# The third period of layer 3: the fourth pair's weight sums and splits at another place in the order

### What does this kernel compute?

```python
x = attention(q, k, v)                      # 2304 x 512
x = maximum(maximum(x @ w1, x @ w2), x @ w3) @ w_out      # 512 -> 768 -> 512
h = x @ moe2_w_in                           # 512 -> 2048   (layer 3)
g = where(h >= 1, h, where(h <= -1, 0, (h + 1) ** 2 / 4))
out = g @ moe2_w_out                        # 2048 -> 512   (layer 4)
```

### Which lines change?

With the periods counted from 0, pair 3's work in period 2 (the third) goes from the middle of the period to its beginning: on VectorE the four sums stand before the period's first addition, on ScalarE the high parts stand right behind the g high parts of the period before, and on GpSimd the low parts stand right behind the g low parts of the period before. Pair 2 in period 1 stays where it was; only its key in the tables is another.

```diff
--- before.py
+++ after.py
@@ -746,7 +746,9 @@
             act.activation(o_sb[:, b % QB, :], acc4[b], ACT.Copy).then_inc(act_out, 1)
 
 
-        W3_IN = {0: 2, 2: 3, 9: 4, 10: 5, 11: 6, 12: 7}
+
+        W3_FIRST = {1: 2, 2: 3}
+        W3_IN = {9: 4, 10: 5, 11: 6, 12: 7}
         W4_IN = {1: 2, 3: 3, 10: 4, 11: 5, 12: 6, 13: 7}
         Y_IN = {HALF_F * (v + (v > TURN)) - 1: v for v in range(1, len(UNIT_PAIR) - 1)}
         for g_at in range(PERIODS):
@@ -759,9 +761,9 @@
             if g_at > 0:
                 g_high(g_at - 1, 2)
                 g_high(g_at - 1, 3)
-            if g_at == 1:
+            if g_at in W3_FIRST:
                 for part in range(3):
-                    w3_parts(W3_IN[0], part)
+                    w3_parts(W3_FIRST[g_at], part)
             if ended is not None:
                 block_out(ended, 5)
             if g_at in Y_IN:
@@ -787,12 +789,12 @@
                 block_out(ends, 1)
             if g_at > 0:
                 copy(g_at, 2)
-            if g_at in W3_IN and g_at > 0:
+            if g_at in W3_IN:
                 w3_parts(W3_IN[g_at], 0)
                 w3_parts(W3_IN[g_at], 1)
             square(g_at, 1)
             g_high(g_at, 1)
-            if g_at in W3_IN and g_at > 0:
+            if g_at in W3_IN:
                 w3_parts(W3_IN[g_at], 2)
             if g_at in Y_IN:
                 y_part(Y_IN[g_at], 3)
@@ -938,7 +940,7 @@
                 dve.tensor_tensor(part_in[:, b, at:at + cols], acc4[b][:, at:at + cols], part_in[:, b, at:at + cols], ALU.add)\
                     .then_inc(dve_out, 1)
 
-        SUMS_IN = {2: 3, 9: 4, 10: 5, 11: 6, 12: 7}
+        SUMS_IN = {9: 4, 10: 5, 11: 6, 12: 7}
         Y_IN = {HALF_F * (v + (v > TURN)) - 1: v for v in range(1, len(UNIT_PAIR) - 1)}
         for g_at in range(PERIODS):
             ends = g_at // HALF_F - 1 if g_at % HALF_F == 0 and g_at // HALF_F - 1 in LEAVE[3:] else None
@@ -947,6 +949,8 @@
                 clamp(g_at - 1, 3)
                 larger(g_at - 1, 2)
                 larger(g_at - 1, 3)
+            if g_at == 2:
+                weight_sums(3)
             if g_at - 1 in Y_IN:
                 y_sum(Y_IN[g_at - 1], 3)
             if ended is not None:
@@ -1061,16 +1065,17 @@
         for m in range(PRODUCTS):
             y_part(0, m)
 
-        W3_IN = {0: 2, 2: 3, 9: 4, 10: 5, 11: 6, 12: 7}
+        W3_FIRST = {1: 2, 2: 3}
+        W3_IN = {9: 4, 10: 5, 11: 6, 12: 7}
         W4_IN = {1: 2, 3: 3, 10: 4, 11: 5, 12: 6, 13: 7}
         Y_IN = {HALF_F * (v + (v > TURN)) - 1: v for v in range(1, len(UNIT_PAIR) - 1)}
         for g_at in range(PERIODS):
             if g_at > 0:
                 g_low(g_at - 1, 2)
                 g_low(g_at - 1, 3)
-            if g_at == 1:
+            if g_at in W3_FIRST:
                 for part in range(W3_LO_PARTS):
-                    w3_part(W3_IN[0], part)
+                    w3_part(W3_FIRST[g_at], part)
             if g_at in Y_IN:
                 y_part(Y_IN[g_at], 0)
             if g_at - 1 in Y_IN:
```

### What does the profiler show before the change?

One profiled execution on the slowest core, in us unless ns is written; L12 is line 12 of the kernel. 1 busy time (PEld: TensorE's weight loads), 2 busy tenths in 40 slices (PEclk: granted clock), 3 DMA queues, 4 the chain that ended last, 5 costly groups with the idle time before them and its releaser, 6 DMA issues.

```text
span 769.9 us, 12651 instructions
## 1 busy us (share of the span) xinstructions
PE 752.1 (98%) x4680; PEld 655.0 (85%) x4680; DVE 330.5 (43%) x759; ACT 334.0 (43%) x809; POOL 312.8 (41%) x242
## 2 busy tenths in 40 slices
PE   5999999999999999999999899999999999999998
PEld 3888777777787888999999798899899899899886
DVE  3363233233223202261334663565766375367334
ACT  5662533542353120354253563365555355345332
POOL 4760111210111070185235873384777266257321
PEclk9999999999999999999999999999999999999999
DMA  8633232132110210020001110001120002201302
GB/s 311 234 103 95 62 96 80 34 101 71 43 43 14 83 56 1 0 80 29 0 1 56 55 47 36 1 29 55 55 83 28 1 1 90 76 0 55 110 1 83
DMA packets 24040, 46.18 MB, mean 60 GB/s; under 512 B 2224, under 2 KB 3632, under 8 KB 23984
## 3 DMA queue, kind: packets, MB, share of 16 engines
q1 hardware_dynamic: 23984, 45.43, 17.7%
HBM read 37.55 MB, written 7.86 MB: 59 GB/s over the span
## 4 chain that ended last, share of the span: by engine, by line
PE 94%; DVE 2%; POOL 1%; ACT 1%; DMA 1%; issue 1%; SPq 0%; DVEq 0%
PE wide L523 30%; PE wide L595 25%; PE bank L575 23%; PE wide L548 8%; PE bank L509 3%; PE wide L487 3%; PE bank L498 2%; POOL w3s L990 1%; DVE part_in L938 0%; DMA q<-q_dram 0%; DMA raw<-w_dram 0%; ACT prob L617 0%; DVE h1s L812 0%; POOL prob L998 0%; ACT pT L631 0%
## 5 line engine op out<-in xcount | busy, mean ns | idle before, releaser
L523 PE MATMUL wide<-xT,w 128*128 128x512 f32 (+1 forms) x1080 | 240.5, 376 | 0.0
L523 PEld LDWEIGHTS wide<-xT,w 128*128 128x128 f32 x1080 | 186.6, 190 | 36.6 <-issue 3.4
L595 PE MATMUL wide<-w4s,gT 128*128 128x512 f32 x864 | 210.1, 392 | 0.0
L575 PE MATMUL bank<-yT,w3s 128*128 128x384 f32 x1008 | 188.2, 337 | 2.2 <-POOL w3s L990 2.2
L595 PEld LDWEIGHTS wide<-w4s,gT 128*128 128x128 f32 x864 | 161.1, 188 | 31.2
L575 PEld LDWEIGHTS bank<-yT,w3s 128*128 128x128 f32 x1008 | 178.2, 188 | 8.4 <-POOL w3s L990 2.6
L990 POOL TENSOR_TENSOR gT<-g,gT 128x384 fp32r<-128x384 f32 x96 | 105.4, 1109 | 178.4 <-ACT gT L612 178.4
L998 POOL TENSOR_TENSOR prob<-prob,row_inv 128x512 f32<-128x512 f32 x36 | 38.2, 1060 | 186.7 <-DVE row_inv L829 186.7
L735 ACT ACTIVATE g_sq<-g_sq,half 128x384 f32<-128x384 f32 x96 | 58.0, 615 | 126.9 <-DVE g_sq L925 126.6
L913 DVE TENSOR_TENSOR pu<-bank,pu 128x384 f32<-128x384 f32 x72 | 40.1, 557 | 141.5 <-PE bank L575 136.5
L843 DVE TENSOR_TENSOR h<-wide,h 128x512 f32<-128x512 f32 (+1 forms) x60 | 38.2, 637 | 104.0 <-PE wide L523 103.4
(11 more groups left out here) (52 smaller groups left out, 538.7 us busy)
## 6 DMA issues: line engine op xcount, KB each, us to landing
v<-v_dram SPq DMA_DIRECT2D x36, 256.0 KB, 2.6
raw<-w_dram SPq DMA_DIRECT2D x16, 512.0 KB, 3.5
k<-k_dram SPq DMA_DIRECT2D x16, 288.0 KB, 3.2
h<-moe_w_dram SPq DMA_DIRECT2D x12, 384.0 KB, 8.0
q<-q_dram SPq DMA_DIRECT2D x16, 256.0 KB, 3.8
part_dram<-o_sb SPq DMA_DIRECT2D x12, 256.0 KB, 2.1
part_in<-part_dram SPq DMA_DIRECT2D x2, 1536.0 KB, 7.2
out_dram<-part_in SPq DMA_DIRECT2D x11, 256.0 KB, 2.1
```

Source lines behind the costliest of these rows:

```text
L523: mm = pe.matmul(acc[gr % 2][:, 0:cols], w123[:, wp, w, kc, c * P:(c + 1) * P], xT[:, x_side(t), xp, kc, 0:cols], start=(kc == x == 0), st ...
L575: mm = pe.matmul(bank[:, 0:MTOK], w3s[j % HALF_F][:, wp, W_OF[m], kc * P:(kc + 1) * P], yT[:, m, yp, kc, :], start=(m in (0, 1, 3) and kc ...
L595: mm = pe.matmul(acc4[b], gT[:, k, gp, tb * P:(tb + 1) * P], w4s[pair_f(g) % HALF_F][:, wp, f, :], start=(first and x == 0), stop=(last an ...
```

### How fast was the old version?

| what | value |
|---|---|
| time, median of 3 runs | 772.2 us (771.97 to 772.84) |
| profiled execution's own time | 771.65 us |
| its span in the profile | 769.9 us |
| PE busy | 752.1 us (98%) |
| DVE, ACT, POOL busy | 330.5, 334.0, 312.8 us (43%, 43%, 41%) |
| granted TensorE clock, all 40 slices | 9 tenths or more |
| wait of PE for `w3s` low parts (L990 on POOL), whole span | 2.2 us, once |

### What happened to the run time?

About level: a run takes 0.36% less time than it did.

| what | before | after |
|---|---|---|
| time, median | 772.65 us (771.97 to 772.89, 6 runs) | 769.6 us (769.43 to 770.18, 6 runs) |
| profiled execution's own time | 771.65 us | 770.18 us |
| its span in the profile | 769.9 us | 768.4 us |
| PE waits in layers 3 and 4 | 2.2 us, on w3s low parts | 0.8 us, no releaser named |

The ratio after to before is 0.9964, with a 95% interval of 0.9951 to 0.9977: 2.8 us less, between 1.8 and 3.8; the two medians themselves lie 3.05 us apart. The two profiled executions differ by only 1.5 us.

The account below looks back on a forecast made before the run. TensorE was taken to bound this part, its only wait in layers 3 and 4 being the one aimed at; 772.2 - 2.5 = 769.7 us, taken as 769.8, range 769.1 to 770.9.

Parts of the forecast that it names:

- The wait and its restart cost 2.5 us: End of the third period: TensorE's wait for GpSimd's last w3 low parts plus slow restart, about 2.5 us.
- The moved work is hidden: Third period's beginning: sums fit beside TensorE's 2.76 us of matmuls; GpSimd's low parts finish near 421 us, some 6 early.
- the bound: VectorE, third period: four sums at 1.11 us each make 4.4 us, delaying the first addition by 1.4 us at most.
- The whole shift reaches the end, with no other wait near: After the third period: TensorE has no slack behind the wait, so the full 2.5 us comes off the kernel's time.

### Why was the prediction right, and what it missed?

The change moved the weight sums and splits of the fourth f chunk pair to the beginning of the third period; 769.8 us was predicted, from 772.2 us for the kernel before, and 769.6 us measured, from 772.65. **The main cause is the one predicted:** TensorE, which bounds the kernel, no longer waits 2.2 us at the end of the third period for GpSimd's last low parts. That period went from 18.18 to 15.64 us.

- *The wait and its restart cost 2.5 us.* Right: 2.54 us in the traces, read as the distance between the same matmul groups of two periods. The wait's own row, 2.2 us, leaves out the slow restart. With only GpSimd's part of the move undone the wait was there again (1.6 us), so it was GpSimd's order that made it.
- *The moved work is hidden.* Right. VectorE's four sums took 3.07 us in a gap of 3.07, and the addition behind them started 0.05 us later; the bound was a delay of 1.4 us. (One sum took 1.25 us, more than the 1.11 that the bound took for the slowest, but two took 0.4.) GpSimd's low parts were ready at 421.13 us; about 421 was estimated. The g low part behind them slipped by 1.9 us and nobody waited for it.
- *The whole shift reaches the end, with no other wait near.* This step failed. The fourth period grew from 15.68 to 16.68 us, with a TensorE pause of 0.77 us at its end. In that period VectorE makes two y sums (sums of layer 3's input blocks for the next token tiles), and GpSimd two g low parts (of layer 4's input). While TensorE came late by its wait, the g low parts did too, and the y sums were almost through when they began. Without the wait the two fall together, and the g low parts take 3.16 us instead of 2.20. GpSimd's work behind them is 1.0 us later in the period (its first y low part ends 6.03 us after the period's start instead of 5.03, its second 12.47 instead of 11.45). The two VectorE clamps that run beside those end 0.2 us behind them in both kernels, so 1.0 us later too, and with them the addition that frees the fifth period's bank. With these sums cut to 8 of 384 columns, in a kernel that so leaves part of its work out, the pause was gone and the kernel took 768.37 us. With the wait all but removed and no work moved, again in a kernel that leaves work out, the pause came too (0.40 us). So the cause is the shift of TensorE, not the work that was moved. I had looked for waits that existed, and not for how near the next one was: in the old trace the addition ended at 444.95 us and the product that needs it began at 445.3.
- *What was left out: the clock.* In two further profiles of the unaltered old kernel, with equal times up to the wait, the granted clock stayed at 1.00 behind it in one (771.42 us) and fell to 0.50, the lower of its two levels (1.2 GHz), in the other (772.84 us), where twelve matmuls took 4.28 us instead of 2.76. The profile that the prediction rested on happened to be one without the drop. How often it comes is read from the mean clock of each execution, and that is an inference. The two profiles that show the drop, this one and one of the old kernel with its y sums moved, have a mean clock of 0.991, with a drop at 15 to 30 us, in the attention part, beside it; a profile of the changed kernel that has this early drop alone has 0.993. Of 32 old executions 20 had 0.991, and 7 had 0.997 or 0.998, which no profile covers and which fit the late drop alone. These 27 have a median of 772.76 us, the other five of 771.73. None of the 11 executions of the changed kernel has such a value: they have 1.00 or 0.993. Nor has any of 23 executions of four variants in which that wait is gone, while 10 of 11 do with the wait kept and only the y sums moved. So, as far as the mean clock shows it, removing the wait also took the drop away. Its price is 1.5 us in the pair of profiles and 1.0 us between the medians of the 27 and the five; over 27 of 32 executions this makes 0.9 to 1.3 us on average.

The sum is then 2.5 - 1.0 and 0.9 to 1.3, or 2.4 to 2.8 us, where the ratio 0.9964 is 2.8 us, between 1.8 and 3.8. **That the forecast met the time was in part luck: the two terms that it left out nearly cancel.** It also started from 772.2 us, 0.45 below the 772.65 measured later, and so forecast a saving of 2.4 us. Profile against profile, 771.65 and 770.18 us, the gain is only 1.5 us = 2.5 - 1.0, since neither has a drop of the clock.

With only GpSimd's part of the move undone the kernel took 770.94 us, and its ten executions have a mean clock of 1.00 or 0.993: no sign of the drop behind a wait of 1.6 us. That would fit its 1.6 us of gain where the shorter wait gives 0.6; it is not shown by two profiles of this kernel, one with the drop and one without.

What stays open: why a wait of 2.2 us is followed by the drop in one execution and not in the next. No run here tells it.

### What carries over to other kernels?

When a wait of the bounding engine is removed, ask what the other engines did in it: they lose the same time, so list the next needs of that engine with their slack, and count slacks under the removed wait as new waits. A wait's price is read from the distance between equal points of two periods, and from more than one profiled execution, as the clock behind it can differ. Two engines that slow each other can be set apart in time: with those two y sums made a period earlier, in an idle stretch of VectorE, the same kernel took 768.71 us, against 769.9 us without on the same chip.

### What did the runs show of the hardware?

A clamp or comparison on VectorE took a fixed time where one input was in PSUM (`bank`) and a varying one where all that it read was in SBUF (`pu`, `g_sq`), where GpSimd's instructions read too. Instructions of L927 (clamp) and L932 (comparison), 400 to 757 us, changed kernel (min/median/max ns):

```profile
L927 DVE TENSOR_SCALAR g_sq<-pu x69: 359/383/1793, 401.4 to 756.3; 128x384 f32<-128x384 f32 x69
L927 DVE TENSOR_SCALAR g_sq<-bank x23: 543/557/558, 411.6 to 756.8; 128x384 f32<-128x384 f32 x23
```

```profile
L932 DVE TENSOR_TENSOR g<-pu,g_sq x68: 557/560/1579, 403.2 to 753.5; 128x384 f32<-128x384 f32 x68
L932 DVE TENSOR_TENSOR g<-bank,g_sq x22: 543/556/558, 412.8 to 742.4; 128x384 f32<-128x384 f32 x22
```

The clamp of 1.79 us ended at 434.44, 0.2 us behind GpSimd's y low part, which ended at 434.23. That is no accident: the same clamp took 0.79 us in the old kernel, 0.63 with the y sums cut, 1.42 with the wait removed and nothing moved, and 1.00 with the y sums a period earlier, and each time it ended 0.21 or 0.22 us behind that y low part. The Trainium skill, page "SBUF — State Buffer", section "SBUF: two separate sides", says that VectorE and GpSimd share a port pair under an exclusive lock that is held for a whole instruction, so that the other blocks; on VectorE's side it names the two-port modes and instructions with two inputs in SBUF. By that rule an SBUF clamp would cost its 0.36 us plus what is left of GpSimd's instruction, or 1.94 us here; 1.79 was measured, and in all five kernels it was 0.14 or 0.15 us under that sum. These rows agree with the rule but for that.

The second thing is that a TensorE wait of 2.2 us can cost 4 us: 2.2 of waiting, 0.3 of restart and 1.5 at half the granted clock. The last part was there in one of three profiles of the old kernel, and by the mean clock in 27 of 32 executions.
